# The border between two expert layers: weight sums a pair earlier, token places later, second matrix requested and rounded first

## The diff under test

GpSimd: the last pass of the pair loop is written out; in it the sums of the first two weight slices (`sums_w1`) stand before the second store of the pair before the last, a row gather that nothing used is gone, and the rests (`lows_w1`) wait until VectorE has combined three row pairs. VectorE: `token_places` moves from before the last pair's evacuation to after the last group that makes logits; the last logits are collected one step later, and TensorE returns them behind P4 and not P2. SyncE requests expert 0's second matrix once the last block is done, ahead of the reload of the stored rows; ScalarE rounds its first three quarters in the first group (`last_early`), the fourth at that group's end. TensorE runs the last `product2` before `transpose_early(2)` and not after. Two waits of ScalarE for gathers go, and the final wait for the output stores is SyncE's, not GpSimd's.

```diff
@@ SyncE
+            last_block = sp.value_load(tab[0:1, TAB_L:TAB_L + 1], min_val=TILES - 1, max_val=MAXB - 1)
+            last_pair = sp.snap(last_block >> 1, min_val=TILES // 2 - 1, max_val=PAIRS - 1)
+            sp.wait_ge(block_done, last_pair * 2 + 2)
+            load_w2(0, 0)
+
             sp.wait_ge(y_stored, 1)
             for i in range(3):
                 for m in (i + 6, i + 9):
                     sp.dma_start(acc[:, m, :], yd[:, m, :]).then_inc(y_loaded[i + 3], 16)
-            load_w2(0, 0)
...
+            sp.wait_ge(out_stored, 16 * TILES)
@@ GpSimd
-            with pool.Fori(0, PAIRS - 1) as i:
-                with pool.If(i < last_pair):
+            pair_before = pool.value_load(tab[0:1, TAB_H:TAB_H + 1], min_val=TILES - 3, max_val=MAXB - 3)
+            pair_before = pool.snap(pair_before >> 1, min_val=TILES // 2 - 2, max_val=PAIRS - 2)
+            with pool.Fori(0, PAIRS - 2) as i:
+                with pool.If(i < pair_before):
                     for c in range(2):
                         pool.wait_ge(xT_done, i * 2 + (c + 2))
                         gather_x(i * 2 + (c + 3), 1 - c, i * 2 + (c + 2))
                         store_y(i, c)
+            pool.wait_ge(xT_done, pair_before * 2 + 2)
+            gather_x(pair_before * 2 + 3, 1, pair_before * 2 + 2)
+            store_y(pair_before, 0)
             sums_w1(0, 0)
             sums_w1(0, 1)
+            store_y(pair_before, 1)
+            pool.wait_ge(x2_combined, 3)
             lows_w1(0, 0)
             store_y(last_pair, 0)
             lows_w1(0, 1)
...
             hold(6).then_inc(y_stored, 1)
+            pool.wait_ge(x2_transposed, OPS)
             split_w2(0, 0)
...
-            pool.wait_ge(out_stored, 16 * TILES)
@@ ScalarE
+                first = begin and g == 0
...
-                w2_now = u % 2 == 0 and j == (1 if begin and u == 0 else 0)
-                if w2_now:
+                w2_now = u % 2 == 0 and j == 0
+                if w2_now and not first:
                     w2_round(e, u // 2, 0, begin=(begin and u == 0))
...
                 if w2_now:
-                    w2_round(e, u // 2, 3)
+                    w2_round(e, u // 2, 3, begin=first)
...
-            act.wait_ge(xr_loaded[0], last_pair * 16 + 32)
-            act.wait_ge(xr_loaded[1], last_pair * 16 + 16)
...
-            up_evacuate(0, 0, 0, after_p1=next_early, hook=lambda: early_round(6))
+            def last_early():
+                early_round(6)
+                for c in range(3):
+                    w2_round(0, 0, c, begin=True)
+
+            up_evacuate(0, 0, 0, after_p1=next_early, hook=last_early)
@@ VectorE
             for i in range(3):
                 x2_combine(i)
-            token_places()
             y_evacuate(last_pair, 0)
...
-            up_finish(0, 1, 1, after_c11=last_logits)
+            up_finish(0, 1, 1, after_c22=last_logits)
+            token_places()
             dve.wait_ge(global_max, 1)
@@ TensorE
             keep_busy(4, 5)
-            pe.wait_ge(hT_split, last_pair * 2 + 2)
+            product2(1, last_pair * 2 + 1, last_pair * 2 + 2)
             transpose_early(2)
-            product2(1, last_pair * 2 + 1, last_pair * 2 + 2)
             pe.wait_ge(y_copied, last_pair * 2 + 2)
             transpose_early(3)
...
-            up(0, 1, 1, behind={"P6": lambda: gate2(3), "P2": lambda: gate2_return(3)})
+            up(0, 1, 1, behind={"P6": lambda: gate2(3), "P4": lambda: gate2_return(3)})
```

## What the kernel has to compute

```python
def reference(**kwargs):
    attn_out = _attn_ref(**attn_kwargs)                # windowed attention with sinks, 2 x 8 heads x 768 x 64
    x = attn_out.transpose(0, 2, 1, 3).reshape(B * S, H * D)      # 1536 x 512
    x = _moe_ref(x=x, **moe_kwargs)                    # first layer: each token to one of 8 experts
    return _moe2_ref(x=x, **moe2_kwargs)               # second layer: all tokens through all 8 experts

def _moe_ref(x, modality_id, w_gate, modality_bias, w1, w2):
    ...
    for e in range(E):
        mask = e_idx == e
        h = np.maximum(x[mask] @ w1[e], 0.0)
        out[mask] = gate_w[mask, None] * (h @ w2[e])

def _moe2_ref(x, w_gate, w1, w2):
    logits = x @ w_gate
    logits = logits - logits.max()
    P = np.exp(logits)
    for _ in range(8):
        P /= P.sum(1, keepdims=True) + 1e-09
        P /= P.sum(0, keepdims=True) + 1e-09
        P *= N / E
    for e in range(E):
        h = np.maximum(x @ w1[e], 0.0)
        out += P[:, e:e + 1] * (h @ w2[e])
```

## The kernel as it stood

| | |
|---|---|
| median of 3 runs | 1397.54 us (1396.48 to 1398.26) |
| the profiled execution | 1394.88 us, span 1393.3 us |
| PE busy | 1358.8 us, 98% |
| DVE / ACT / POOL busy | 709.3 (51%) / 451.1 (32%) / 427.1 us (31%) |
| granted TensorE clock, mean | 0.995 |
| chain that ended last | PE 92%, DVE 4%, ACT 1%, POOL 1%, issue 1% |

### Profiler output for the unedited kernel

How to read it: one execution, slowest core, us unless ns; L and a number is a source line. 1 busy time by engine, 2 the same in 40 slices (tenths; PEclk the granted TensorE clock), 3 DMA queues, 4 the chain that set the end, 5 groups by cost and what they waited for, 6 DMA issues and landing times.

```text
span 1393.3 us, 21531 instructions
## 1 busy us (share of the span) xinstructions
PE 1358.8 (98%) x7415; PEld 1208.0 (87%) x7416; DVE 709.3 (51%) x1310; ACT 451.1 (32%) x871; POOL 427.1 (31%) x599
## 2 busy tenths in 40 slices
PE   8999989999899999999999999999999999999997
PEld 7999678888778899988889999888899998888996
DVE  7886582143645545544444554544444554444443
ACT  6887432232333422322122231312222232212221
POOL 3111021113313641605234150514324160523431
PEclk9999999999999999999999999999999999999998
DMA  6450362131201111110101011110101111110111
GB/s 125 101 113 32 130 241 84 38 120 38 92 31 31 31 31 38 42 39 34 30 30 30 30 30 45 45 30 30 30 30 30 38 35 43 35 31 30 30 45 45
DMA packets 96959, 73.60 MB, mean 53 GB/s; under 512 B 45488, under 2 KB 78288, under 8 KB 96912
## 3 DMA queue, kind: packets, MB, share of 16 engines
q1 hardware_dynamic: 92560, 62.20, 14.9%
q0 software_dynamic: 3984, 10.78, 2.3%
q10 hardware_dynamic: 368, 0.02, 0.0%
HBM read 62.75 MB, written 10.23 MB: 52 GB/s over the span
## 4 chain that ended last, share of the span: by engine, by line
PE 92%; DVE 4%; ACT 1%; POOL 1%; issue 1%; DMA 0%; DVEq 0%; POOLq 0%; ACTq 0%
PE ps L2125 37%; PE ps L2100 32%; PE ps L1968 5%; PE ps L1946 5%; PE ps L1766 3%; PE ps L1700 1%; PE ps L1726 1%; PE ps L1712 1%; PE ps L1760 1%; PE ps L1880 1%; PE ps L1955 1%; PE ps L1685 1%; PE ps L1775 1%; PE ps L1926 0%; PE ps L2045 0%
## 5 line engine op out<-in xcount | busy, mean ns | idle before, releaser
L2125 PE MATMUL ps<-w_hi,h_hi 128*128 128x512 f32 x768 | 300.1, 391 | 2.7 <-POOL w_lo L740 2.7
L1603 DVE SCALAR_TENSOR_TENSOR acc<-ps,mix,acc 128x512 f32<-128x512 f32 x180 | 135.1, 751 | 329.3 <-PE ps L2125 323.7
L2100 PE MATMUL ps<-x_hi,w_hi 128*128 128x384 f32 x896 | 301.0, 336 | 1.5 <-ACT t_u L992 0.7
L2100 PE MATMUL ps<-x_hi,w_lo 128*128 128x384 f32 x896 | 299.8, 335 | 0.0
L2125 PE MATMUL ps<-w_hi,h_lo 128*128 128x512 f32 x768 | 299.7, 390 | 0.0
L2100 PE MATMUL ps<-x_lo,w_hi 128*128 128x384 f32 x896 | 299.6, 334 | 0.0
L2125 PE MATMUL ps<-w_lo,h_hi 128*128 128x512 f32 x768 | 299.5, 390 | 0.0
L733 POOL TENSOR_TENSOR w_lo<-w_raw,w_hi 128x256 fp32r<-128x256 f32 x224 | 158.2, 742 | 81.9 <-ACT w_hi L965 81.8
L2125 PEld LDWEIGHTS ps<-w_hi,h_hi 128*128 128x128 f32 x768 | 144.2, 188 | 36.0 <-DVE h_lo L1561 5.0
L2100 PEld LDWEIGHTS ps<-x_hi,w_hi 128*128 128x128 f32 x896 | 168.2, 188 | 4.4 <-ACT t_u L992 1.0
L2125 PEld LDWEIGHTS ps<-w_hi,h_lo 128*128 128x128 f32 x768 | 144.1, 188 | 30.6
(11 more groups left out here) (306 smaller groups left out, 1752.0 us busy)
## 6 DMA issues: line engine op xcount, KB each, us to landing
w_raw<-in_moe_w_dram SPq DMA_DIRECT2D x64, 256.0 KB, 2.9
w_raw<-in_moe_w_dram SPq DMA_DIRECT2D x16, 1024.0 KB
first_raw<-in_moe_w_dram SPq DMA_DIRECT2D x4, 1024.0 KB, 8.2
stage_a<-in_moe_w_dram SPq DMA_DIRECT2D x4, 1024.0 KB, 5.6
stage_b<-in_moe_w_dram SPq DMA_DIRECT2D x4, 1024.0 KB, 8.5
y_rows_dram<-y_blk POOLq DMA_DIRECT2D x14, 256.0 KB
q_raw<-in_q_dram SPq DMA_DIRECT2D x12, 256.0 KB, 3.3
k_raw<-in_k_dram SPq DMA_DIRECT2D x12, 256.0 KB, 4.2
```

Source lines behind the costliest of these rows:

```text
L1603: dve.scalar_tensor_tensor(out=acc[:, m, :], in0=ps[:, 4 + t % 3, :], scalar=mix_flat[:, bass.ds(e + m * (E + 1), 1)], in1=acc[:, m, :], o ...
L2100: last = pe.matmul(ps[:, bank, 0:CT], w_part[:, j, w, ks], x_part[:, x, k, cols], start=(opens and k == 0 and h == 0), stop=(k == 1 and h ...
L2125: last = pe.matmul(ps[:, 4 + t % 3, :], h_part[j][:, a, t // 3, ts], w_part[:, 2 * j + a, :], start=(j == 0 and a == 0 and n == 0), stop=( ...
```

## Expected

TensorE, busy 98% of the span, was taken to bound the kernel; 5.4 + 1.9 + 2.7 - 2.2 = 7.8 us, plus 0.2 us for the last wait, gave 1389.5 us, range 1386.5 to 1393.5.

## Measured

The edit saved 0.71% of the run time.

| | before | changed |
|---|---|---|
| median | 1397.01 us (1395.19 to 1398.26, 4 runs) | 1387.38 us (1385.71 to 1387.54, 4 runs) |
| span of the profiled execution | 1393.3 us | 1385.8 us |

The ratio is 0.9929, 95% interval 0.9917 to 0.9941: 9.6 us less. The change lies inside the range forecast.

What follows compares the result with a forecast made beforehand.

Steps and rivals of the forecast that it cites:

- Combinations at half the time, the last second product 5.4 us earlier: Border between layers: without GpSimd's sums beside them, twelve VectorE combinations take about 5 us, not 10; product starts 5.4 us earlier.
- The token places as 3.0 us in front of that product: Border: VectorE's token places, 352.2 to 355.2, stand 3.0 us ahead of the rounding rest that the last second product awaits.
- The full clock for that product, 1.9 us: Last second product: without idle time ahead, full clock expected, 5.46 us and not 7.37 for 24 matmuls; 1.9 us gained.
- The early second matrix, 2.7 us: Second layer: loading the second matrix early should remove TensorE's 2.7 us wait for its rounding rests.
- 2.2 us given back before the first row scaling of the mixing matrix: Ahead of the first row scaling: token places cost 3.1 us, less 0.9 spared by later last logits; 2.2 us lost.
- 0.2 us for the last wait on SyncE: Kernel's end: the final wait, on SyncE, counted as a gain of 0.2 us.
- The forecast way to the slower side: Late scaling lowers TensorE's clock, late second matrix holds ScalarE in first group: 7.8 us and 2 more lost, 1399.5; slower 0.03.

## Review

### Why the prediction was right, with three terms mis-sized

The kernel became 9.6 us faster (1387.4 us, from 1397.0) where 8.0 were forecast (1389.5 us, from 1397.5). The main cause is the one given: GpSimd's weight sums, which ran beside VectorE's combinations of the returned rows, moved a pair earlier, and its first rests behind the combinations. With that order alone changed in the kernel before it took 1391.6 us, 4.3 less than the kernel before beside it, and the way from the last transposes of hidden rows to the second layer's first product fell from 18.2 to 12.1 us; the whole change has 11.4. With that order alone put back into the changed kernel it took 1390.8 us, 3.4 more. A pair earlier the sums cost nothing: the last transposes of hidden rows start 24.02 us behind those of two blocks earlier, before and after. The total came out nearer than its terms: three of them were off by 1.2 to 1.9 us, and their errors partly cancelled, which is luck.

- **Combinations at half the time, the last second product 5.4 us earlier.** Right: 0.42 us each and not 0.85, the product 5.15 us earlier, 4.47 of it with GpSimd's order alone; the other 0.68 are, by subtraction, TensorE's order (the last second product ahead of a group of transposes), which the forecast did not name and which no run changed alone. The forecast laid the slow combinations to the weight sums, but its own row, 0.83 us at 351.35, ran beside GpSimd's rests: the sums ended at 348.4, and the last four of the twelve combinations lay beside the rests. So the wait that holds the rests back belongs to the cause too; how much of it, no run shows. The Trainium skill (SBUF — State Buffer, "SBUF: two separate sides") says that a VectorE instruction with two inputs in SBUF and a GpSimd instruction that reads SBUF lock each other out of a shared pair of ports, whichever starts first holding it for its whole length. The trace agrees in the main: with GpSimd's order put back the combinations took 0.79 to 0.96 us again. Beside the sums the two engines' instructions started in step, one for one, 0.89 us apart. That is more than either engine's spacing alone (0.40 and 0.73 us) and less than the sum of 1.13.
- **The token places as 3.0 us in front of that product.** The reading was incomplete, and the measured time owes this move nothing; how much of its 5.4 us the forecast laid to it, it does not say. With the places alone put back into the changed kernel, the product started as early as with the whole change, since VectorE had 3.0 us to spare there once the sums were gone, and then another 1.0 us of waiting for ScalarE. The places counted (2.5 us) only while the sums were late. Moving them bought nothing and made TensorE wait 2.2 us for the first row scaling where 0.35 would do; without that move the kernel took 1386.3 us, 1.1 less, which lies inside the intervals.
- **The full clock for that product, 1.9 us.** Right in kind, 1.6 us in the two profiled executions: 5.75 us against 7.35, from the product's first start to its last end. The forecast's 5.46 us is that of a product that followed other matmuls without a wait. The granted clock was 0.51 from 358.8 to 362.2 us before and 1.00 in the product after. It is not a fixed price: with GpSimd's order and the token places both put back, TensorE waited 2.3 us and then 1.0 us ahead of the product, but the low stretch lay between the two, on short transposes ahead of a wait, and the product took 5.74 us. How much of this term is in the medians stays open. For it speaks the mean clock of whole executions, 0.996 to 0.997 in four runs of the changed kernel and 0.991 to 0.995 in fifteen of the kernel before beside the experiments.
- **The early second matrix, 2.7 us.** Mis-sized: it was worth 1.24 us. TensorE's 2.7 us wait for the rounding rests of the second matrix, ahead of the first products with it (the down step), went, but GpSimd now makes them beside VectorE's rests of the first group's hidden values, three of which took 1.57, 1.18 and 1.65 us and not 0.55. So TensorE waits 1.43 us for VectorE in the second group. With the matrix alone put back (1390.1 us) that wait was gone, the 2.7 us were back, and the down step came 1.26 us later.
- **2.2 us given back before the first row scaling of the mixing matrix.** Mis-sized: 1.0 us. The token places lasted 1.9 us there and not 3.0, as GpSimd did not work beside them. The maximum over all partitions had arrived before VectorE began them (with the places put back VectorE takes it up at that point without a wait), so the extra wait was 1.8 us, less 0.9 for the wait behind the last logits that went.
- **0.2 us for the last wait on SyncE.** Mis-sized, and the largest error of the sum: 2.0 us. Moved alone in the kernel before, it gave a ratio of 0.9985 (0.9975 to 0.9996), and the time from the last output store's issue to the end fell from 8.4 to 6.4 us.

Measured in the profiled executions, the terms are 5.15 + 1.60 + 0.01 + 1.24 - 0.99 + 0.12 + 2.05 = 9.2 us. Ahead of the border that of the changed kernel lost 1.7 of them again, to a low stretch that the kernel before did not have there. The forecast way to the slower side, a clock that falls behind the late row scaling, did not come in the profiled execution of the change, but it is real: with GpSimd's order put back the same 2.2 us wait was followed by a granted clock of 0.57 over 4 us, and the kernel took 3.4 us more where its border explains 1.7.

### What to carry to other kernels

Before moving work out of an engine's critical stretch, see whether it is long or only slowed: an elementwise instruction of VectorE at twice its usual time points to GpSimd, and once that is moved, other work may fit in the gap for nothing. Work made earlier on GpSimd must not land beside VectorE's next critical instructions, or part of the gain returns as a new wait. And try a kernel's last wait, for stores that GpSimd issued, on another engine: on SyncE it was worth 2.0 us here.

### What the runs showed of the hardware

- The end of the program came 8.3 to 8.4 us after the last output store's issue where GpSimd held the last wait (two kernels), and 6.3 to 6.4 us where SyncE held it (six kernels). What passes in those 2 us no view shows.
- Two engines slowed each other, not one: GpSimd's weight sums took 0.74 us alone and up to 0.93 beside VectorE's combinations, which took 0.42 alone and up to 0.96.
- After idle time of about 2 to 3 us TensorE's granted clock sometimes fell to its lower level (0.51, that is 1.2 GHz and not 2.4) and sometimes not. Four profiled kernels have the 2.7 us wait for the matrix's rests. The clock did not fall behind it in the kernel before and in the one with GpSimd's order alone changed; it did in the kernel with only the last wait moved (0.79 over 388 to 396 us) and in the one with only the matrix put back (0.73 over 385 to 390). Of three with the 2.2 us wait for the row scaling one shows a fall. What such a stretch costs depends on what falls in it: 1.6 us in a dense product, nothing visible ahead of a wait. A stretch of 3.4 us at 0.51 loses 1.7 us of work, an estimate from the row at 358.8 us of the kernel before; so executions of one kernel can differ by as much as one term of the sum. The Trainium skill (TensorE: Matmul & The Clock Gate, "Part 1: The HAM clock gate (the "warmup" mystery)") says that the clock is granted by how busy TensorE has lately been. These rows agree, in that the low stretches named here lie behind idle time; they do not show what decides between the cases.
